# The head as innermost axis of a convolution's tap band in SBUF

### What does this kernel compute?

```python
def _attn_ref(x, weight):            # x (4, 4224, 192), weight (8, 7)
    B, S, D = x.shape
    H, K = weight.shape
    group = D // H                   # 24 channels of one head
    w = softmax(weight, axis=-1)     # (with 1e-9 added to the sum)
    x_pad = concatenate([zeros((B, K - 1, D)), x], axis=1)
    x_unf = x_pad[:, arange(S)[:, None] + arange(K)[None, :], :].reshape(B, S, K, H, group)
    return einsum('hk,bskhg->bshg', w, x_unf).reshape(B, S, D)

u = xc + low_rank_mix(xc, U, V);  x2 = u + relu(u @ w_ch1) @ w_ch2
u = x2 + real(fft2(x2));          out = u + relu(norm(u) @ w_ch1') @ w_ch2'
```

### Which lines change?

The row of taps, its copy in HBM and the band in SBUF now have the head as their innermost axis. The DMA that builds the band reads, for each partition, one run of 122 x 8 elements, and each product reads the 122 columns of its head with a step of eight elements. VectorE writes the 56 taps of the row through a rearranged view.

```diff
-    taps = hbm("taps", (H, QW))
+    taps = hbm("taps", (QW, H))
-        band = sb("band", [128, H, CT], F32)
+        band = sb("band", [128, CT, H], F32)
-        with nc.sbuf_tensor("tap_row", [1, H, QW], F32) as tap_row:
+        with nc.sbuf_tensor("tap_row", [1, QW, H], F32) as tap_row:
-            e.dma_start(taps.rearrange("(o h) q -> o (h q)", o=1), tap_row[:].rearrange("p h q -> p (h q)")).then_inc(taps_out, 16)
+            e.dma_start(taps.rearrange("(o q) h -> o (q h)", o=1), tap_row[:].rearrange("p q h -> p (q h)")).then_inc(taps_out, 16)
             e.wait_ge(taps_out, 16)
-            e.dma_start(band[:], bass.AP(taps.tensor, 0, [[1, 128], [QW, H], [1, CT]])).then_inc(band_in, 16)
+            e.dma_start(band[:], bass.AP(taps.tensor, 0, [[H, 128], [H, CT], [1, H]])).then_inc(band_in, 16)
...
-                                  band[:, 2 * k + h, :], src[:, :, (2 * k + h) * HD:(2 * k + h + 1) * HD],
+                                  band[:, :, 2 * k + h], src[:, :, (2 * k + h) * HD:(2 * k + h + 1) * HD],
...
-            e.tensor_tensor(tap_row[:, :, N1 - K:N1], cw[:, :, ::-1], wb(0), ALU.mult).then_inc(taps_set, 1)
+            e.tensor_tensor(tap_row[:, N1 - K:N1].rearrange("p q h -> p h q"), cw[:, :, ::-1], wb(0), ALU.mult).then_inc(taps_set, 1)
```

### Where does the old version spend its time?

How to read it: one execution, slowest core, us unless ns; L and a number is a source line. 1 busy time by engine, 2 the same in 40 slices (tenths; PEclk the granted TensorE clock), 3 DMA queues, 4 the chain that set the end, 5 groups by cost and what they waited for, 6 DMA issues and landing times.

```text
span 1224.6 us, 23150 instructions
## 1 busy us (share of the span) xinstructions
PE 1200.6 (98%) x8140; PEld 1179.0 (96%) x8140; DVE 797.8 (65%) x2194; ACT 659.4 (54%) x1735; POOL 422.4 (34%) x541
## 2 busy tenths in 40 slices
PE   6899999999999999999999999999999999999998
PEld 5799999999999999999999999999999999999998
DVE  4555565777666587655557777765656777766654
ACT  5355544444476666444555655644444666565554
POOL 0133342343344354333333355421213344533331
PEclk9899999999999999999999999999999999999999
DMA  8857432233445442223323323221222322322220
GB/s 288 261 168 213 155 125 74 93 117 119 142 146 174 133 138 79 81 91 122 124 76 115 103 94 104 73 89 59 91 71 83 95 91 92 102 87 88 88 69 31
DMA packets 85948, 139.16 MB, mean 114 GB/s; under 512 B 11256, under 2 KB 53859, under 8 KB 85788
## 3 DMA queue, kind: packets, MB, share of 16 engines
q1 hardware_dynamic: 78216, 118.67, 30.5%
q0 software_dynamic: 7616, 18.99, 4.8%
HBM read 81.37 MB, written 59.03 MB: 115 GB/s over the span
## 4 chain that ended last, share of the span: by engine, by line
PE 94%; DMA 2%; DVE 1%; POOL 1%; SPq 1%; ACT 1%; issue 0%; ACTq 0%; POOLq 0%
PE bank L809 20%; PE bank L810 9%; PE bank L790 8%; PE bank L797 7%; PE bank L798 7%; PE bank L794 7%; PE bank L791 7%; PE bank L869 5%; PE bank L813 4%; PE bank L905 4%; PE bank L843 2%; PE bank L928 2%; PE bank L812 2%; PE bank L889 2%; PE bank L926 1%; PE bank L851 1%
## 5 line engine op out<-in xcount | busy, mean ns | idle before, releaser
L1189 DVE SCALAR_TENSOR_TENSOR ht<-bank,ht 128x384 fp32r<-128x384 f32 x528 | 293.8, 556 | 358.0 <-ACT ht L1000 354.0
L1000 ACT ACTIVATE ht<-bank 128x384 fp32r<-128x384 f32 x528 | 259.2, 491 | 487.4 <-PE bank L798 486.9
L809 PE MATMUL bank<-w,ht 128*128 128x384 f32 x1320 | 419.3, 367 | 0.5 <-DVE ub L1197 0.2
L810 PE MATMUL bank<-w,ht 128*128 128x192 f32 x1320 | 330.4, 250 | 0.0
L1436 POOL TENSOR_TENSOR ub<-ub,tmp 128x576 f32<-128x576 f32 x87 | 124.5, 1430 | 438.6 <-DVE ub L1197 298.3
L809 PEld LDWEIGHTS bank<-w,ht 128*128 128x128 f32 x1320 | 248.5, 188 | 3.7 <-issue 2.7
L810 PEld LDWEIGHTS bank<-w,ht 128*128 128x128 f32 x1320 | 251.8, 191 | 0.0
L790 PE MATMUL bank<-uth,w1h 128*128 128x384 f32 x528 | 188.8, 358 | 0.0
L797 PE MATMUL bank<-uts,w1s 128*128 128x384 f32 x528 | 178.8, 339 | 0.6 <-DVE uts L1222 0.6
L794 PE MATMUL bank<-utl,w1h 128*128 128x384 f32 x528 | 178.6, 338 | 0.5 <-DVE utl L1214 0.5
L791 PE MATMUL bank<-uth,w1l 128*128 128x384 f32 x528 | 178.4, 338 | 0.0
(11 more groups left out here) (121 smaller groups left out, 2016.6 us busy)
## 6 DMA issues: line engine op xcount, KB each, us to landing
ub<-x_two SPq DMA_DIRECT2D x44, 288.0 KB, 3.0
mix<-mixed SPq DMA_DIRECT2D x44, 288.0 KB, 3.3
out<-ub SPq DMA_DIRECT2D x43, 288.0 KB, 2.2
xin<-in_x SPq DMA_DIRECT2D x12, 864.0 KB, 6.9
x_conv<-xin SPq DMA_DIRECT2D x12, 756.0 KB
f1t<-f_copy SPq DMA_DIRECT2D x44, 198.0 KB, 2.4
vch<-v_split SPq DMA_DIRECT2D x42, 192.0 KB, 2.6
mixed<-rowk SPq DMA_DIRECT2D x88, 74.2 KB
```

What stands on the lines that cost most here:

```text
L809: e.matmul(dn[t][:, 0:2 * D], hh, w2[ph][:, m, :], start=(m == 0), stop=False)
L810: mm = e.matmul(dn[t][:, 0:D], hl, w2[ph][:, m, 0:D], start=False, stop=False)
L1000: e.activation(hth[q % 4], up[q % 3][:, 0:TOK], ACT.Relu).then_inc(act_h, 1)
L1189: e.scalar_tensor_tensor(htl[q % 4], up[q % 3][:, 0:TOK], 0.0, hth[q % 4].bitcast(F32), ALU.max, ALU.subtract).then_inc(dve_l, 1)
```

### What were the times without the change?

| | |
|---|---|
| median of three runs | 1225.4 us |
| profiled execution, its own time | 1226.46 us |
| span of the profiled execution | 1224.6 us |
| TensorE matmul (PE) busy | 1200.6 us, 98% |
| TensorE weight load (PEld) busy | 1179.0 us, 96% |
| VectorE busy | 797.8 us, 65% |
| ScalarE busy | 659.4 us, 54% |
| chain that ended last: PE | 94% |
| chain that ended last: the convolution's products | 4% |
| granted TensorE clock, mean | 0.997 of full speed |

### Faster or slower?

The kernel now needs 0.96% more time.

| | before | after |
|---|---|---|
| median | 1225.34 us (4 runs) | 1237.19 us (4 runs) |
| lowest to highest | 1224.91 to 1226.44 us | 1236.59 to 1237.41 us |
| span of the profiled execution | 1224.6 us | 1235.2 us |
| TensorE matmul (PE) busy | 1200.6 us | 1212.3 us |
| TensorE weight load (PEld) busy | 1179.0 us | 1191.6 us |

The kernel became slower: the ratio is 1.0096, with a 95% interval of 1.008 to 1.0112. The two profiled executions differ by 10.6 us in span. Of the engines, only TensorE has clearly more busy time to show, 11.7 us of matmuls.

What follows compares the result with a forecast made beforehand. The prediction took TensorE, busy 98% of the span, to bound the kernel. 1225.4 us less 0.5 us at the start, with the stepped loads hidden, gave 1224.9 us; it predicted 1225.0 us, range 1223.6 to 1235.0.

Steps and rivals of the forecast that it cites:

- its slack: Band weight loads: a contiguous load needs 111 ns for 122 columns against the matmul's 182 ns, leaving about 70 ns.
- The step that failed: Band weight loads in the convolution products: reading elements 32 B apart likely lengthens loads by no more than 60%, costing nothing.
- The rival that the prediction named: Convolution products: step halves load rate, 222 ns, 40 ns over the matmul, 256 records, 10 us, 1234.9 us; slower: chance 0.37.
- The gain that was counted: Start: band lands in about 3 us, a little over 1 us less; 0.5 us of it counted at the end.

### Why was the prediction wrong?

The prediction was no change, 1225.0 us, at most 1235.0; the kernel took 1237.19 us, against 1225.34 before.

**The main cause** is that a weight load of 122 float32 elements 32 B apart takes 325 ns instead of 185, and then needs a record every 230 ns where the matmul needs 182 (216 columns) or 162 (192 columns). With the reads alone made contiguous again the kernel took 1225.98 us; with the step alone put into the kernel before it took 1236.45 us (both then read other taps, so their output is not the convolution). The pace of the products in the main loop accounts for 9.96 us of the 10.6 us between the two profiled executions. The other 0.6 us lie in the start, and whether the step put them there isn't shown.

**What held.** The prediction put the need of a contiguous load at about 111 ns of spacing and its slack at about 70 ns, with TensorE on the path nearly all the time, so that what sticks out is paid record by record. The runs bear this out. With a step of three elements the load grew by 58 ns, and only the narrow records, with 50 ns of slack, became longer, by 4 to 5 ns each. With the matmuls doubled to 432 moving columns the stepped load lasted 303 ns and cost 1.7 us in all.

**The step that failed** is "I think it likely that a step does not slow it by more than that", that is by 60% of 111 ns. The argument was that a weight load takes its columns slowly as it is, 0.9 ns each, so that a slower read would hide behind this pace. It does not hide: each element read by itself adds about 1 ns to those 0.9 (303 - 185 = 118 ns over 122 columns, with the doubled matmuls, where the load is not held up), so the need doubled to 230 ns. The 60% itself holds only for matmuls of 182 ns: for the 192-column records, 162 ns, it is some 45%. No row of the kernel before had a stepped weight load, and the rate of a contiguous one says nothing of what it would do under a step. The argument deserved far less weight than it got. The rival that the prediction named, a load at half the rate that needs 222 ns, was the right mechanism, at 1234.9 us; the need measured was 230 ns.

**Why the rival was still 2 us short.** It took 40 ns for each of 256 records, 10.2 us. The 192 records of the main loop lose more, 48 ns with 216 columns and 65 ns with 192, since a narrow matmul hides less: 10.0 us where 40 ns each gave 7.7. The 64 records of the start were to give 2.6 us. Their first 32 took 8.9 us before and after, the other 32 became 1.8 us longer, and at the first group of the main loop 0.6 us was left. Even that can be scatter: with the step alone that group began 0.12 us earlier than in the kernel before. So 10.2 us is near the 10.6 us between the profiled spans partly by luck, as the two errors nearly cancel. The 0.5 us of gain that was taken off did not come, and the medians differ by 11.85 us, which is more than the spans do; the interval of the ratio, 9.8 to 13.7 us, holds both. With the step alone the medians differed by 10.7 us. The upper end of the range, 1235.0 us, stood at the rival's own time and left it no room.

**The gain that was counted** did not come. A little over 1 us of the band's landing time was to go, and 0.5 us of it was counted at the end. The band landed after 4.14 us both times. With the queue held behind it until it had landed, 128 runs of 3,904 B landed in 3.44 us and 1,024 of 488 B in 3.88, one profiled execution each. The estimate was scaled from another transfer, of 288 KB in 3.3 us, and left out what follows the band on the queue. Nor did an earlier band help where it was tried: with the band cut into four DMAs the first product started 1.1 us earlier and the kernel took 1228.75 us, 0.2% more; the three added issues delay other loads too, so the worth of the earlier band alone isn't shown.

### What carries over to other kernels?

Before a weight load is given a step, compare its need with the time of the matmul in front of it, for the narrowest record: with a step of eight float32 elements the load needed about 1.9 ns a column here instead of 0.9, and what sticks out is paid once for every record. A step of two float32 elements was free and one of four was not, so interleave by pairs if something must be interleaved. The band's DMA of 488 KB, with other loads behind it on the queue, gained nothing from runs eight times as long; look at what lands behind a transfer before reshaping an operand for its sake.

### What did the runs show of the hardware?

- Weight loads of 122 float32 columns took 185, 191, 243, 319 and 325 ns with steps of 1, 2, 3, 4 and 8 elements: flat, then steep, then flat again. The step of three costs about half of what every element by itself costs (58 of 118 ns). Steps of two to four have one kernel each with other taps; for two there is also a whole kernel, 190 ns.
- The price is about the same for fp32r: 99 columns with a step of eight follow each other every 190 ns instead of 90, and 528 such loads cost 47.2 us.
- The stepped load lasts 303 ns with a matmul of 432 columns in front of it and 325 ns with one of 216, where it sets the pace itself. The longer figure is thus not the bare cost of the read; what it holds besides isn't shown.
- Runs eight times as long brought the landing of a 488 KB DMA forward by 0.44 us when it was alone (one profiled execution each), and not visibly with other loads behind it.
